# Two routed layers after linear attention: an empty first pass of TensorE's expert loop, and rows loaded ahead of weights

## The diff under test

`plan` gets a ninth entry: entry 0 is zero, and the experts' sizes stand in entries 1 to 8. TensorE's loop runs over nine passes. In the first it reads entry 0, which VectorE clears at the start, so it skips both kinds of unit; then, under a test that holds only there, it waits for the plan, runs the warming matmuls and turns the first rows, which stood ahead of the loop before. The other engines still make eight passes. As TensorE's counter is one higher, `w_split_lo` starts at one expert's slices. There are fewer warming matmuls ahead of the plan (60 and 40 become 20 and 20) and after it (90 and 80 become 60 and 60). In layer two SyncE now issues an expert's w2 behind the rows of that expert's own first unit, and not behind the w1 of that expert during the one before it.

```diff
         safe = sb("safe", [P, 1])
         safe_b = sb("safe_b", [P, 1], BF16)
         safe_count = sb("safe_count", [1, 1], I32)
-        plan = [sb(f"plan{m}", [1, 4, E], I32) for m in range(2)]
+        plan = [sb(f"plan{m}", [1, 4, E + 1], I32) for m in range(2)]
 
         raw_w = sb("raw_w", [P, SLICES, SW])
         w_hi = sb("w_hi", [P, SLICES, SW], F32R)
...
         def in_range(value, low, high):
             return nc.s_assert_within(value, low, high, skip_runtime_bounds_check_because="made so by the plan")
 
-        def over_experts(engine, m, unit):
+        def over_experts(engine, m, unit, before_units=None):
 
 
             small_size, large_size = SIZES[m]
-            engine.wait_ge(plan_ready[m], 1)
-            with engine.Fori(0, E) as e:
-                both = engine.value_load(plan[m][0:1, 2, bass.ds(e, 1)], min_val=1, max_val=PACK * (N // large_size + E + 1))
+            if before_units is None:
+                engine.wait_ge(plan_ready[m], 1)
+            with engine.Fori(0, E if before_units is None else E + 1) as e:
+                entry = e + 1 if before_units is None else e
+                both = engine.value_load(plan[m][0:1, 2, bass.ds(entry, 1)], min_val=0, max_val=PACK * (N // large_size + E + 1))
                 sizes = both & (PACK - 1)
                 u0 = both >> PACK_BITS
                 small = sizes & 1
...
                     with engine.Fori(0, larges) as j:
                         unit(e, u0 + small + j, large_size, j, small, larges)
                         settle(engine)
+                if before_units is not None:
+                    settle(engine)
+                    with engine.If(e < 1):
+                        before_units()
+                        settle(engine)
                 settle(engine)
 
         def in_first(engine, m, size, j, small, body):
...
         def within(value, low, high):
             return nc.s_assert_within(value, low, high, skip_runtime_bounds_check_because="the If around it")
 
-        def wait_split(engine, we, halves_of_w):
-
-            engine.wait_ge(w_split_lo, SLICES * we + SLICES // 2 * halves_of_w)
+        def wait_split(engine, nth, halves_of_w):
+
+            engine.wait_ge(w_split_lo, SLICES * nth + SLICES // 2 * halves_of_w)
 
         def x_part(g):
 
...
                         load_mixed(size, e * REG + j * LARGE + small * (0 if size == SMALL else SMALL))
 
                         def second_weights():
-                            sp.wait_ge(w_split_lo, SLICES * e)
+                            wait_split(sp, e, 2)
                             settle(sp)
                             load_w2(0, e)
 
...
                             settle(sp)
                             with sp.If(e < E - 1):
                                 pad(within(e + 1, 1, E - 1))
-                            wait_split(sp, e, 1)
+                            wait_split(sp, e + 1, 1)
                             settle(sp)
                             with sp.If(e < E - 1):
                                 load_w1(0, within(e + 1, 1, E - 1))
...
                     sp.wait_ge(f["kept"], last + 1)
                     settle(sp)
                     load_mixed(SMALL, 0)
-                    sp.wait_ge(w_split_lo, SLICES * E)
+                    wait_split(sp, E, 2)
                     load_w2(1, 0)
                     continue
 
...
                     load_rows(size, e * REG + j * SIZES[1][1] + small * (0 if size == SIZES[1][0] else SIZES[1][0]))
 
                     def weights_of_next():
+                        with sp.If(e > 0):
+                            wait_split(sp, we, 2)
+                            settle(sp)
+                            load_w2(1, e)
                         sp.wait_ge(f["xt"], KD)
                         settle(sp)
                         with sp.If(e < E - 1):
                             e_next = within(e + 1, 1, E - 1)
-                            wait_split(sp, we, 1)
+                            wait_split(sp, we + 1, 1)
                             settle(sp)
                             load_w1(1, e_next)
                             pad(e_next)
-                            wait_split(sp, we, 2)
-                            settle(sp)
-                            load_w2(1, e_next)
 
                     in_first(sp, 1, size, j, small, weights_of_next)
 
...
             pe.wait_ge(safe_known, 1)
             logits(KD * B - 1, ps_logit_end)
             rank(gs[0], B + 1, C, ps_rank, ps_count)
-            JUNK_A, JUNK_B, JUNK_C = (6, 4), (9, 8), 1
+            JUNK_A, JUNK_B, JUNK_C = (2, 2), (6, 6), 1
             keep_warm(bank_a, JUNK_A[0])
 
             def exact_pass():
...
                 if m == 0:
                     pe.matmul(ps_logit_u, zeros[:], zeros[:, 0:MIXED_SLOTS * 16].rearrange("p (c x) -> p c x", c=MIXED_SLOTS),
                               start=True, stop=True)
-                    pe.wait_ge(plan_ready[0], 1)
-                    keep_warm(bank_a, JUNK_B[0])
-                    take_mixed(0)
-                    settle(pe)
-                    keep_warm(bank_y, JUNK_C)
-                    over_experts(pe, 0, unit_mixed)
+
+                    def first_rows():
+                        pe.wait_ge(plan_ready[0], 1)
+                        settle(pe)
+                        keep_warm(bank_a, JUNK_B[0])
+                        take_mixed(0)
+                        settle(pe)
+                        keep_warm(bank_y, JUNK_C)
+
+                    over_experts(pe, 0, unit_mixed, first_rows)
                     last = total_units(pe, 0)
                     route_logits(last, (2,))
                     turn_rows(last, (0, 1))
...
                         if slot == 0:
                             take_rows(u + 1)
 
-                pe.wait_ge(plan_ready[1], 1)
-                keep_warm(bank_a, JUNK_B[1])
-                take_rows(0)
-                settle(pe)
-                keep_warm(bank_y, JUNK_C)
-                over_experts(pe, 1, unit_rows)
+                def first_rows():
+                    pe.wait_ge(plan_ready[1], 1)
+                    settle(pe)
+                    keep_warm(bank_a, JUNK_B[1])
+                    take_rows(0)
+                    settle(pe)
+                    keep_warm(bank_y, JUNK_C)
+
+                over_experts(pe, 1, unit_rows, first_rows)
 
 
         @block.scalar
...
                 dve.sem_inc(f["row"], 3)
             ch = Chain(dve, dstep)
             ch.link(dve.memset(worst[:], 1.0))
+            for m in range(2):
+                ch.link(dve.memset(plan[m][:], 0.0))
+            dve.sem_inc(w_split_lo, SLICES)
             ch.link(dve.memset(onehot_b[:], 0.0))
             dve.wait_ge(const_ready, 1)
 
...
                 ch.link(dve.memset(before, 0.0))
                 ch.link(dve.tensor_tensor_scan(first, units, before, 0.0, ALU.add, ALU.add))
                 ch.link(dve.tensor_tensor(before, first, units, ALU.subtract))
-                ch.link(dve.scalar_tensor_tensor(out=plan[m][:, 2, :], in0=before, scalar=float(PACK), in1=sizes,
+                ch.link(dve.scalar_tensor_tensor(out=plan[m][:, 2, 1:E + 1], in0=before, scalar=float(PACK), in1=sizes,
                                                  op0=ALU.mult, op1=ALU.add))
                 ch.link(dve.tensor_copy(plan[m][:, 3, 0:1], first[:, E - 1:E]))
                 ch.link(dve.memset(onehot_b[:], 0.0))
```

More of the change, by code:

```diff
@@ L1516, in count_rows @@
                 ch.link(dve.tensor_tensor(counts, next_slot[0:1, 0, :], area_start[0:1, :], ALU.subtract))
-                dve.tensor_copy(plan[m][:, 0, :], counts).then_inc(counts_ready[m], 1)
+                dve.tensor_copy(plan[m][:, 0, 0:E], counts).then_inc(counts_ready[m], 1)
                 return counts
             def whole(ch, m, dst, src, shift):
-                ch.link(dve.tensor_copy(plan[m][:, 1, :], src))
-                ch.link(dve.tensor_single_scalar(plan[m][:, 1, :], plan[m][:, 1, :], shift, ALU.arith_shift_right))
-                ch.link(dve.tensor_copy(dst, plan[m][:, 1, :]))
+                quotient = plan[m][:, 1, 0:E]
+                ch.link(dve.tensor_copy(quotient, src))
+                ch.link(dve.tensor_single_scalar(quotient, quotient, shift, ALU.arith_shift_right))
+                ch.link(dve.tensor_copy(dst, quotient))
             def finish_plan(ch, m, units, sizes):
```

## What the kernel has to compute

```python
def _moe_ref(x, expert_emb, tau, w1, w2):
    xn = x / (norm(x) + 1e-06); en = expert_emb / (norm(expert_emb) + 1e-06)
    logits = xn @ en.T / tau
    expert_idx = np.argmax(logits, axis=1)
    gate_w = softmax(logits)[np.arange(N), expert_idx]
    for e in range(E):
        mask = expert_idx == e
        h = np.maximum(x[mask] @ w1[e], 0.0)
        out[mask] = gate_w[mask, None] * (h @ w2[e])
    return out

def _moe2_ref(x, w_skip, w_gate, w1, w2):
    do_compute = x @ w_skip > 0
    out = x.copy()
    xc = x[do_compute]
    # e_idx, gate_w: argmax and softmax of xc @ w_gate
    for e in range(E):
        mask = e_idx == e
        h = np.maximum(xc[mask] @ w1[e], 0.0)
        y[mask] = gate_w[mask, None] * (h @ w2[e])
    out[do_compute] = xc + y
    return out

def reference(q, k, v, f_logit, moe, moe2):
    # state = f * state + k v^T ; y = q state, per token, then heads side by side: x (3072 x 384)
    return _moe2_ref(_moe_ref(attention(q, k, v, f_logit), *moe), *moe2)
```

## Baseline

| what | value |
|---|---|
| median of three runs | 716.15 us (714.46 to 719.25) |
| profiled execution, its own time / span | 720.02 us / 718.2 us |
| busy PE / DVE / ACT | 673.0 / 433.3 / 306.5 us |
| mean granted TensorE clock | 0.957 |
| chain that ended last | PE 83%, issue 5%, DMA 4%, DVE 4% |
| first unit of layer one, first L939 | at 220.43 us |
| gap behind that unit, in the chain | 2.90 us of issue, at 251.53 us |
| first unit of layer two, first L939 | at 510.08 us |
| granted clock 486 to 511 us (between the layers) | 0.73 |

### One profiled run, no edit

How to read it: one execution, slowest core, us unless ns; L and a number is a source line. 1 busy time by engine, 2 the same in 40 slices (tenths; PEclk the granted TensorE clock), 3 DMA queues, 4 the chain that set the end, 5 groups by cost and what they waited for, 6 DMA issues and landing times.

```text
span 718.2 us, 15819 instructions
## 1 busy us (share of the span) xinstructions
PE 673.0 (94%) x5152; PEld 645.5 (90%) x5153; DVE 433.3 (60%) x929; ACT 306.5 (43%) x514; POOL 169.0 (24%) x195
## 2 busy tenths in 40 slices
PE   5999999999879989999999999996969999998897
PEld 4999899999878989999999999995969999998797
DVE  5768888979446464738283755644437446455652
ACT  3656556655304333534343343431526435444640
POOL 5322235252430004041322314044010110110111
PEclk9989999999569999999999999997899999999999
DMA  9366876672135252707161644501564555546310
GB/s 181 75 131 130 192 169 153 130 171 47 58 112 195 82 171 105 247 32 258 36 238 60 227 145 145 208 33 58 165 220 146 181 191 170 182 155 230 122 34 22
DMA packets 144217, 100.68 MB, mean 140 GB/s; under 512 B 106319, under 2 KB 135098, under 8 KB 144176
## 3 DMA queue, kind: packets, MB, share of 16 engines
q1 hardware_dynamic: 137008, 87.42, 41.8%
q0 software_dynamic: 7168, 12.73, 4.9%
HBM read 79.46 MB, written 30.08 MB: 153 GB/s over the span
## 4 chain that ended last, share of the span: by engine, by line
PE 83%; issue 5%; DMA 4%; DVE 4%; ACT 2%; SPq 1%; DVEq 0%; POOL 0%; POOLq 0%; ACTq 0%
PE bank_a L939 6%; PE banks_y L811 6%; PE bank_a L941 6%; PE bank_a L940 6%; PE banks_s L790 4%; PE banks_y L948 4%; PE banks_y L949 3%; PE banks_y L950 3%; PE banks_y L962 3%; PE banks_y L803 2%; DMA xs<-sorted_rows 2%; PE bank_b L939 2%; PE bank_b L940 2%; PE bank_b L941 2%; PE banks_y L741 2%
## 5 line engine op out<-in xcount | busy, mean ns | idle before, releaser
L1349 DVE TENSOR_TENSOR w_lo<-raw_w,w_hi 128x768 fp32r<-128x768 f32 x128 | 115.0, 951 | 46.1 <-ACT w_hi L1088 46.1
L939 PE MATMUL bank_a<-x_hi,w_hi 128*128 128x384 f32 (+2 forms) x288 | 98.3, 341 | 6.3 <-issue 6.1
L1088 ACT ACTIVATE w_hi<-raw_w 128x768 fp32r<-128x768 f32 x128 | 99.1, 836 | 10.5 <-issue 10.5
L941 PE MATMUL bank_a<-x_hi,w_lo 128*128 128x384 f32 (+2 forms) x288 | 96.0, 333 | 0.0
L940 PE MATMUL bank_a<-x_lo,w_hi 128*128 128x384 f32 (+2 forms) x288 | 96.0, 333 | 0.0
L640 POOL DMA_INDIRECT sorted_rows<-row_send,slot_idx x32 | 34.0, 1061 | 212.4 <-DVE slot_idx L1676 193.7
L650 POOL DMA_INDIRECT out<-row_send,out_idx x24 | 23.6, 985 | 190.5 <-DVE row_send L1743 175.0
L939 PEld LDWEIGHTS bank_a<-x_hi,w_hi 128*128 128x128 f32 x288 | 54.5, 189 | 9.4 <-issue 7.6
L1275 ACT ACTIVATE h_hi<-bank_a 128x384 fp32r<-128x384 f32 (+1 forms) x48 | 21.6, 450 | 78.7 <-PE bank_a L941 78.6
L941 PEld LDWEIGHTS bank_a<-x_hi,w_lo 128*128 128x128 f32 x288 | 54.5, 189 | 0.7
L940 PEld LDWEIGHTS bank_a<-x_lo,w_hi 128*128 128x128 f32 x288 | 54.6, 190 | 0.6
(11 more groups left out here) (268 smaller groups left out, 1600.9 us busy)
## 6 DMA issues: line engine op xcount, KB each, us to landing
raw_w<-in_moe_w SPq DMA_DIRECT2D x30, 1536.0 KB
sorted_rows<-pad_row SPq DMA_DIRECT2D x8, 582.0 KB
raw_f<-in_f_logit SPq DMA_DIRECT2D x32, 144.0 KB, 3.2
raw_k<-in_k SPq DMA_DIRECT2D x32, 144.0 KB, 3.1
raw_q<-in_q SPq DMA_DIRECT2D x32, 144.0 KB, 3.5
raw_v<-in_v SPq DMA_DIRECT2D x32, 144.0 KB, 2.9
xs<-sorted_rows SPq DMA_DIRECT2D x11, 388.0 KB, 4.6
xs<-sorted_rows SPq DMA_DIRECT2D x19, 194.0 KB, 4.2
```

What stands on the lines that cost most here:

```text
L939: pe.matmul(bank, hi, x_hi[:, kd, 0:size], start=(kd == 0), stop=False)
L941: ins = pe.matmul(bank, lo, x_hi[:, kd, 0:size], start=False, stop=(kd == KD - 1))
L1088: act.activation(w_hi[:, sl, :], raw_w[:, sl, :], ACT.Copy).then_inc(w_split_hi, 1)
L1349: dve.tensor_tensor(w_lo[:, sl, :], raw_w[:, sl, :], w_hi[:, sl, :].bitcast(F32), ALU.subtract).then_inc(w_split_lo, 1)
```

## Timing with the edit

Run time went down by 2.4%.

The changed kernel takes 699.81 us (697.99 to 700.34, four runs) beside 716.34 us of the kernel before in the same comparison: a ratio of 0.9761, with a 95% interval of 0.9724 to 0.9799, or 16.5 us less. The forecast was 703.7 us with a range of 698 to 711.

What follows compares the result with a forecast made beforehand. The prediction took TensorE, busy 94% of the span, to bound the kernel. Its terms, 7 us of waits, 3.5 of clock and 2 for the loop's first return, sum to 12.5 us: from 716.15 to 703.7 us, range 698 to 711.

Steps and rivals of the forecast that it cites:

- 7 us of waits: Layer two: with rows issued ahead of weights, 7 of TensorE's 8.6 us of waits for rows are won.
- 3.5 us of clock: Layer two, stretches with a wait: granted clock 0.93 against 1.00, 1.8 us each; of three times that, 3.5 us counted.
- The later weights: Layer two: in a short unit the weights leave less than a microsecond later, having already waited for the split.
- The pads: Layer two, first expert: pad rows issued behind a weight load may hold the rest of the 8.6 us of waits.
- The term for the empty pass: First return of TensorE's loop, 2.57 us of issue in layer two, about as much in layer one: 2 us won over both.
- the empty pass's own return: TensorE's loop, both layers: this return comes after the first rows, under only ten warming matmuls, so only part is won.
- The test in the loop: TensorE's loop: one more test per expert takes some issue time off the empty pass's gain; no separate size given.
- The strongest way to end slower: Return jump and halved warming start both layers at half clock; later second-half weights stall most layer-two experts: about 722 us.

## Looking back

### Why the prediction was right, and where it was off

The kernel went from 716.34 to 699.81 us; 703.7 was forecast, with 12.5 us of gain where 16.5 came.

**The main cause is the order of loads in layer two.** With that order alone in the kernel before, it took 707.27 us, beside 715.88 us of the kernel before in that comparison: 8.6 us less by the medians, 11.7 us by the ratio of 0.9837 (interval 5.8 to 17.5). With everything but that order, it took 711.14 us, 11.3 us above the changed kernel. In the traces the order is worth 8.9 us of layer two in the old loop and 10.8 us with the empty pass. In the old order SyncE sent an expert's 1.5 MB of w2, which had to wait until the buffer was split, and the rows that TensorE needed next stood behind it. TensorE waited three times, 8.6 us in all, and in the changed kernel not once inside the layer. The prediction took 7 us of waits and 3.5 us of clock, 10.5 together. Between the two kernels that differ by the order alone, both with the empty pass, layer two differs by 10.8 us (203.65 and 192.88): 7.3 us are the three waits, and 3.5 us the rest, with a granted clock that fell behind two of them. This term was right in mechanism and size. In the old loop it gave less, 8.9 us, because the loop's first return cost more there once the rows were early (4.32 us of issue in place of 2.57).

**The clock came back with the waits.** Of one shape of matmul, 128 x 384 float32, the kernel before has these behind its first wait for rows (TensorE's timeline: start us, us, line):

```profile
526.33 0.85 PE L1031 MATMUL bank_a<-ident,xs 128*128 128x128 f32 x6 [3.03 <-DMA xs<-sorted_rows]
...
528.30 0.53 PE L1038 MATMUL bank_b<-w_hi,h_hi 128*128 128x384 f32 x1
528.62 0.53 PE L1039 MATMUL bank_b<-w_lo,h_hi 128*128 128x384 f32 x1
```

and the changed kernel these at the same place:

```profile
518.31 0.34 PE L1050 MATMUL bank_b<-w_hi,h_hi 128*128 128x384 f32 x1
518.49 0.34 PE L1051 MATMUL bank_b<-w_lo,h_hi 128*128 128x384 f32 x1
```

From start to start that is 0.32 us against 0.18: the lower of the clock's two levels, 1.2 GHz, against 2.4 GHz. From 526 to 530 us the granted clock of the kernel before was 0.67, and TensorE had stood idle for 3.03 us just ahead. The windows of 24 to 26 us around the three waits had a granted clock of 0.93 before, and it is 1.00 in the changed kernel at the same places. A wait of 3 us therefore cost TensorE more than 3 us.

**The later weights cost nothing, though they leave later than I said.** The prediction had w2 leave less than a microsecond later in a short unit. Counted from the turn of rows before it, the first w2 of the loop leaves at 13.0 us instead of 9.2, the last two at 18.0 and 14.6 instead of 16.8 and 14.4, and those between from 0.8 us sooner to 2.9 us later. No matmul of layer two waits for a split in either kernel, so that step was off in size and harmless. The pads (filler rows that SyncE writes into `sorted_rows`), which the prediction thought might still hold the first rows, do hold them: SyncE waits 5.1 us for them in the kernel with the new order alone and 4.1 us in the changed one. TensorE felt it with the old loop only, by 1.1 us; in the changed kernel the rows leave in time.

**The term for the empty pass was mis-sized: 2 us over both layers were forecast, and the pass with the fewer warming matmuls, without the new order, gave 4.1 us (interval 1.1 to 6.9; 4.7 us by the medians).** The step that failed was where the loop's return would be paid. The prediction held that the empty pass's own return, which comes behind the first rows, would stand open under ten warming matmuls. In the changed kernel there is no issue gap ahead of either layer's first unit; what it waits for is the low part of its rows, 0.68 and 0.91 us:

```profile
217.21 0.43 PE L947 MATMUL bank_a<-x_hi,w_hi 128*128 128x384 f32 x1 [0.68 <-DVE x_lo L1706]
```

Once the pass has been made, the returns are cheap. In layer one, from the second turn of rows to the third, the three kernels with the old loop took 35.5, 38.4 and 37.6 us (as it was; with the new order of loads; with fewer warming matmuls), and the four with an empty pass 31.1 to 31.2 us. The return's gap and the slow clock behind it are thus worth 4.3 to 7.2 us in layer one, and the trace of before had caught a cheap one. In layer two the same stretch took 26.3 us before and 24.2 us with the pass and the old order of loads; with the new order it took 28.1 us in the old loop and 22.7 us in the changed kernel.

**What the pass takes back.** Two costs stand against it, and the prediction named only the second:

- The pass overran the plan. TensorE's timeline in the changed kernel, layer one and layer two:

```profile
209.26 5.40 PE L874 MATMUL bank_a<-ones,before 128*128 128x128 bf16 x60 [10.68 <-issue]
...
493.86 3.91 PE L874 MATMUL bank_a<-ones,before 128*128 128x128 bf16 x44 [7.55 <-issue]
```

  In layer one the plan was there at 204.6 us, and the warming began 4.7 us later, where before it began 0.1 us later; in layer two it began 2.7 us later. Thirty fewer warming matmuls gave part of that back in layer one, and its first unit still begins 2.4 us later against the end of the attention. That the 10.7 us are the pass and not a wait for the plan is shown by the kernel in which the first rows stood ahead of the empty pass: both layers' first units waited 10.73 us, and the whole took 722.78 us.
  So what the cheap returns gained in layer one was spent there. From the last one-hot of the attention to the plan of layer two the changed kernel takes 295.4 us, the kernel before 295.0. The other two kernels with the old loop take 298.3 and 296.4 us there, the other two with the changed kernel's loop 294.5 and 296.6, so layer one may have gained a little, but no more than the spread of single executions. What the pass surely paid lies in layer two.
- The test in the loop costs issue time. From the third turn of rows to the last in layer one, the three kernels without it and without the pass took 197.7 to 197.8 us and the three with it 200.1 to 200.2. Without the test but with the pass it was 198.5 us. So 1.6 us of the 2.4 are the test's; where the other 0.8 us lie was not traced. At the first large unit the gap is 0.30 us in the kernel before and this in the changed one:

```profile
311.39 0.46 PE L947 MATMUL bank_a<-x_hi,w_hi 128*128 128x448 f32 x1 [0.66 <-issue]
```

**The fewer warming matmuls did nothing by themselves:** 717.65 us beside 715.88 in the same comparison, ratio 1.0006 (0.9969 to 1.0043). The start of layer two got 1.5 us shorter in the changed kernel (13.85 to 12.31 us from the plan to the first matmul), 12.51 us with the pass and the old order, and stayed at 13.81 us with the fewer warming matmuls alone, so it came with the pass. In the changed kernel SyncE issues the first rows 6.5 us behind the plan's copy, in the kernel before 7.6 us. But the pass by itself is not enough: with the pass kept and the 20 warming matmuls ahead of the plan left out, SyncE issues them 7.6 us behind it again and the start takes 13.24 us. What sets SyncE's time there is open.

**The strongest way to end slower** (both layers starting at half clock, weights late) did not occur: the first unit's matmuls run 0.17 us apart in layer one, the granted clock is 1.00 over the first unit of layer two, and no wait for weights appeared.

**What TensorE waits for in these gaps** stands in the trace's record of the instruction queue, of which the page of the profile has one line, the same for the kernel before and the changed one:

```profile
q8 instruction: 24, 0.39, 0.2%
```

These are 24 transfers of 16 KB, and their times are in the trace. In the kernel before, five start in layer one, at 210.2, 221.7, 237.2, 250.0 and 253.0 us, the last of them inside the gap of 251.5 to 254.4 us; the next starts at 510.9 us, in layer two. In the changed kernel the five start between 198.8 and 209.3 us, four of them inside the gap of 10.68 us and the fifth at its end, and the next at 489.2 us. In the kernel with the empty pass behind the first rows, which differs from the changed one in TensorE's program alone, four start inside the 10.73 us of layer one. So this queue brings TensorE's instructions: the pass moves their loading ahead of the work, and the later returns of the loop load nothing, which fits their being cheap. Of the six gaps at a first return in the three kernels with the old loop, five have a transfer that starts inside and ends within 0.6 us of the gap's end; in the sixth, the longest (4.32 us), the nearest start 1.1 us ahead of it and 0.1 us behind it. That the engine waits for these transfers is read from these times, and what the rest of a gap is made of is not shown.

The Trainium skill says, in "Runtime: NRT & Kernel Launch", section "Instruction fetch mechanics", that a taken branch whose target lies outside the window held on chip must fetch it before execution goes on. The trace agrees where the loop is new to the engine: 10.73 us for a pass that computes nothing and jumps over both kinds of unit, with transfers inside. By that sentence alone every return of a loop this long should pay again; here the first one costs 2.6 to 4.3 us of issue, and later ones nothing to 0.7 us with no transfer, and the measurement decides.

### What to carry to other kernels

When two transfers stand in one engine's queue and the first has to wait for its buffer, look at which the busy engine needs first: here the swap of a small load of rows with a large load of weights was worth 8.9 us of layer two in one pair of kernels and 10.8 us in the other, and more than the waits alone (7.5 and 7.3 us), since the clock fell behind most of them. A pass of a loop that does nothing is not free on TensorE (10.7 us here), so put it where the engine waits anyway, and measure how long that wait is; where it is shorter than the pass, the rest goes on the path. Cut both traces at common events before you explain a difference: 5.6 us of the 22.0 lay in a stretch that the change had all but left alone.

### What the runs showed of the hardware

- An empty pass over a loop with two large bodies cost the same 10.73 us in two loops of different bodies, with TensorE otherwise idle and the first rows there.
- TensorE's instructions came in transfers of 16 KB. Five fell in layer one and three in layer two in each of the seven kernels, the last by the second unit of a loop; from 254.5 to 510.8 us, over seven more passes of the first loop, the kernel before has none.
- The first return of such a loop costs more than the later ones: 2.57 to 4.32 us of issue in the three kernels with the old loop, over both layers, against at most 0.7 us afterwards. In layer two it was 2.57 and 2.75 us where TensorE had waited 3.0 us for rows half a unit before, and 4.32 us where that wait was 1.1 us. Whether the wait gave the sequencer a start was not tested.
- Starting the pass 1.1 us sooner in layer one let the first three warming matmuls run 1.8 us sooner against the plan, but a second gap of 2.30 us opened behind them (1.90 us in layer two), 0.2 us after a transfer of instructions had started, and the others ran 1.0 us later than in the changed kernel.
- A wait of 2.15 us was followed by a lower granted clock in one execution (0.63 from 656 to 660 us, the kernel before), and one of 2.22 us at the same place by none in another (1.00, the pass with the old order of loads).
- One more test and jump per pass of TensorE's loop showed as 0.3 to 0.4 us of issue ahead of a large unit in layer one and as nothing measurable in the equal units of layer two (79.2 and 79.3 us for three).
